# Order of scores and turned probabilities in the attention steps of a clustered attention with two MLP layers

### What does this kernel compute?

```python
q_assign = np.argmax(np.einsum('bhsd,hcd->bhsc', q_n, c_n), axis=-1)   # B, H, S, D = 2, 8, 768, 64
k_assign = np.argmax(np.einsum('bhsd,hcd->bhsc', k_n, c_n), axis=-1)
mask = q_assign[:, :, :, None] == k_assign[:, :, None, :]
scores = np.where(mask, scale * np.matmul(q, k.transpose(0, 1, 3, 2)), -1e9)
attn = np.exp(scores - np.max(scores, axis=-1, keepdims=True))
attn = attn / (np.sum(attn, axis=-1, keepdims=True) + 1e-09)
out = np.matmul(attn, v)
...
h = x @ w_in;  g = np.maximum(h, 0.0) + np.log1p(np.exp(-np.abs(h)));  x = g @ w_out   # 1536 x 512 x 2048
h = x @ w_in2; g = h * np.clip(h + 3.0, 0.0, 6.0) / 6.0;               y = g @ w_out2
```

### Which lines change?

In each step the call that turns the probabilities of tile g now stands behind the scores of tile g + 2 and their extras. In the last two steps, which have no scores to compute, it stands ahead of the dense layer's first product, as before.

```diff
             for n in range(NH):
                 for j in range(NT):
                     g = NT * n + j
-                    turn_probs(g)
                     if g + 2 < TILES:
                         if n + 2 < NH and j < 2:
                             score(g + 2, extra=lambda: similarities(n + 2, j))
...
                         else:
                             score(g + 2)
-                    else:
+                    turn_probs(g)
+                    if g + 2 >= TILES:
                         pe.wait_ge(x_lo_ready, PAIRS // 2)
                         first_product(0, 0, g + 2 - TILES, g + 2 - TILES)
                     if j >= HALF_TILES:
```

### Where does the old version spend its time?

The page is one execution under the profiler, slowest core; times in us unless marked ns, Lnnn a source line. Parts: engine busy times, 40 slices in busy tenths (PEclk is TensorE's granted clock), DMA queues, the critical chain, the costliest instruction groups (busy, mean ns, idle before and its releaser), DMA issues.

```text
span 812.9 us, 12600 instructions
## 1 busy us (share of the span) xinstructions
PE 784.5 (97%) x3945; PEld 659.3 (81%) x3945; DVE 460.4 (57%) x849; ACT 332.0 (41%) x621; POOL 397.4 (49%) x323
## 2 busy tenths in 40 slices
PE   6899999998999999999999999999999999999997
PEld 5788898887888877877888788878888888888885
DVE  3588889888688454454444544464444444444442
ACT  2487887877688423342333333331111211121111
POOL 2535666657487175444444345444444444444441
PEclk9699999999899999999999999999999999999999
DMA  7176767868762432323223223322323423324301
GB/s 201 53 184 148 183 165 167 185 151 231 171 137 54 134 94 88 103 78 104 80 101 103 77 80 101 104 78 103 104 80 101 156 81 100 104 80 154 103 26 53
DMA packets 53244, 93.46 MB, mean 115 GB/s; under 512 B 9680, under 2 KB 16336, under 8 KB 53200
## 3 DMA queue, kind: packets, MB, share of 16 engines
q1 hardware_dynamic: 52944, 92.32, 40.5%
q10 hardware_dynamic: 256, 0.59, 0.3%
HBM read 64.52 MB, written 4.77 MB: 85 GB/s over the span
## 4 chain that ended last, share of the span: by engine, by line
PE 86%; ACT 3%; issue 3%; DVE 2%; DMA 2%; SPq 2%; POOL 1%; ACTq 0%; DVEq 0%; POOLq 0%
PE pt_ps L960 24%; PE s_ps L941 11%; PE s_ps L943 11%; PE s_ps L942 10%; PE o_ps L960 8%; PE pt_ps L910 7%; PE o_ps L928 6%; PE s_ps L894 4%; PE s_ps L896 3%; ACT probs L591 2%; PE s_ps L865 2%; DMA oh_dram<-oh_rows 1%; DVE neg_max L747 1%; DMA ka<-oh_dram 1%; ACT tops_t L575 1%
## 5 line engine op out<-in xcount | busy, mean ns | idle before, releaser
L542 POOL TENSOR_TENSOR w_in_lo<-w_in_raw,w_in_hi 128x512 fp32r<-128x512 f32 x92 | 119.0, 1293 | 292.7 <-DVE w_out_hi L769 292.7
L941 PE MATMUL s_ps<-x_hi,w_in_hi 128*128 128x512 f32 (+1 forms) x384 | 151.6, 395 | 5.6 <-POOL w_out_lo L543 4.4
L943 PE MATMUL s_ps<-x_hi,w_in_lo 128*128 128x512 f32 (+1 forms) x384 | 151.2, 394 | 0.0
L942 PE MATMUL s_ps<-x_lo,w_in_hi 128*128 128x512 f32 (+1 forms) x384 | 150.1, 391 | 0.0
L653 ACT ACTIVATE act_b<-s_ps,three 128x512 f32<-128x512 f32 x48 | 33.1, 690 | 221.0 <-PE s_ps L943 221.0
L543 POOL TENSOR_TENSOR w_out_lo<-w_out_raw,w_out_hi 128x512 fp32r<-128x512 f32 x92 | 119.7, 1301 | 0.0
L821 DVE SCALAR_TENSOR_TENSOR hid_f<-act_b,s_ps 128x512 f32<-128x512 f32 x48 | 33.0, 688 | 138.8 <-ACT act_b L653 138.8
L753 DVE TENSOR_TENSOR p_lo<-pt_ps,p_hi 128x512 fp32r<-128x512 f32 x144 | 97.0, 682 | 23.6 <-ACT p_hi L600 21.9
L819 DVE SCALAR_TENSOR_TENSOR hid_f<-s_ps,act_b 128x512 f32<-128x512 f32 x48 | 33.2, 692 | 133.9 <-ACT act_b L648 133.9
L600 ACT ACTIVATE p_hi<-pt_ps 128x512 fp32r<-128x512 f32 x144 | 85.8, 597 | 51.7 <-PE pt_ps L910 51.3
L747 DVE TENSOR_REDUCE neg_max<-s_ps 128x1 f32<-128x768 f32 x96 | 91.0, 948 | 8.2 <-PE s_ps L896 8.2
(11 more groups left out here) (114 smaller groups left out, 1401.3 us busy)
## 6 DMA issues: line engine op xcount, KB each, us to landing
w_in_raw<-in_w_in SPq DMA_DIRECT2D x96, 256.0 KB, 2.6
w_out_raw<-in_w_out SPq DMA_DIRECT2D x96, 256.0 KB, 2.9
qk_raw<-in_qk SPq DMA_DIRECT2D x16, 384.0 KB, 3.6
v_raw<-in_v SPq DMA_DIRECT2D x16, 192.0 KB, 4.0
qa<-qk_hi SPq DMA_DIRECT2D x16, 192.0 KB, 3.4
qb<-qk_hi SPq DMA_DIRECT2D x16, 192.0 KB, 3.6
inv_all<-inv_dram SPq DMA_DIRECT2D x16, 192.0 KB, 3.8
o_low<-o_sb SPq DMA_DIRECT2D x16, 192.0 KB, 3.2
```

The lines of the kernel that those rows point to most:

```text
L542: pool.tensor_tensor(w_in_lo[:, s], w_in_raw[:, s], w_in_hi[:, s].bitcast(f32), ALU.subtract).then_inc(wl_ready, 1)
L941: pe.matmul(h_ps[j], w_in_hi[:, j, d], hi, start=d == 0, stop=False)
L942: pe.matmul(h_ps[j], w_in_hi[:, j, d], lo, start=False, stop=False)
L943: last = pe.matmul(h_ps[j], w_in_lo[:, j, d], hi, start=False, stop=d == DT - 1)
```

### What were the times without the change?

| what | value |
|---|---|
| median of 3 runs | 813.28 us (812.43 to 813.54) |
| profiled execution, its own time | 814.69 us |
| its span | 812.9 us |
| PE busy | 784.5 us, 97% of the span |
| ScalarE (ACT) busy | 332.0 us, 41% |
| VectorE (DVE) busy | 460.4 us, 57% |
| first to last exponential of the attention | 25.2 to 262.5 us |
| PE in 120 to 160 us | 39.35 of 40 us busy, granted clock 1.00 |
| PE in 200 to 240 us | 36.22 of 40 us busy, granted clock 0.91 |
| largest wait of PE from 60 to 260 us | 3.1 us, once, for the DMA ka<-oh_dram |
| six similarity matmuls (line 865), at 190.32 us | 0.75 us |

### What was predicted before the run?

The attention chain, with the scores now inside, was to set the pace: 3.1 us a step against 2.455, 61 us in some 94 steps. 813.3 + 61 - 3 gives about 872 us, range 850 to 892.

### What happened to the run time?

New time over old: 1.0855, so slower.

The kernel takes 882.99 us after the change (median of 4 runs, 880.98 to 883.89) against 813.39 us before (4 runs, 812.43 to 813.54): 69.6 us more, a ratio of 1.0855 (95% interval 1.0834 to 1.0876). The profiled execution after has a span of 882.1 us, 69.2 us more than before.

The account below looks back on a forecast made before the run.

Parts of the forecast that it names:

- this chain: Attention: exponential, turn, copy, next exponential, 2.0 us with 0.26 us of slack; the change puts 0.77 us of scores inside.
- The plain step: Attention step without similarities after the change: 2.0 + 0.1 + 0.77 = 2.87 us.
- The extras: Similarities going with the scores in attention, about 0.75 us in two steps of six, bringing the step to 3.1 us.
- The step before: Attention step in the kernel before the change: 2.455 us, from twenty steps taking 49.1 us.
- The DMA wait that slower steps absorb: The one DMA wait of 3.1 us, which slower steps may absorb; counted as 3 us less.
- a fall of the clock: Worse case: the granted clock falls in the new gaps, taking the time beyond the range; no separate chance given.

### Why was the prediction right, and where its sizes were off?

**The cause.** In each step the change put the scores of the tile two ahead between an exponential and the turn (the six transposes) of its probabilities. ScalarE takes the next exponential only behind the copy of that turn, so the scores, 0.80 us, and whatever goes with them, became part of a loop that runs once a step: 2.97 us from one exponential's end to the next in a step without similarities, link by link in the trace. TensorE, which had set the pace at 14.6 us a head of six steps, now waits for the exponential, and a head takes 19.1 us. The number that shows it: with the changed order of TensorE kept, but the exponentials on ScalarE moved ahead of the copies (and the maxima on VectorE ahead of the subtractions), the kernel took 826.9 us in place of 883.0; with the maxima alone moved it stayed at 881.0. So 56 of the 69.6 us hang on the order of ScalarE together with that of VectorE, and VectorE's alone is worth nothing. The 56 are a net figure: with TensorE's order of before, the same orders of the other two engines took 843.7 us, 30 more than before. The other 13.5 us over the 813.4 of before are not split further by a run; in that kernel TensorE is busy for 39.4 of 40 us, a head takes 15.3 us, 0.7 more than before, and the first head 2.2 more.

The prediction named this chain, said that it had only 0.26 us of slack beside 0.77 us moved in, and gave 872 us, in a range of 850 to 892 (the terms as written, 813.3 + 61 - 3, make 871.3). Measured were 883.0. The Trainium skill, "Perfetto Trace Analysis", section "Tensor Engine Instruction (MATMUL, LD_WEIGHTS)", states that ScalarE's queue is strictly first in, first out; the trace agrees: in a step after the change, the maximum had ended at 193.80, and the exponential that needed it started at 194.62, behind the copy that had waited for the turn.

**The plain step**, the chain of 2.1 us from the trace before with 0.77 of scores moved in, was forecast at 2.87 us on average. Measured: 2.98 with a copy of four turned blocks, about 2.75 with one of two (2.81 less 0.06 for finding the assignments); mean 2.86. That term was right.

**The extras were mis-sized.** The prediction added 0.25 us a step for the similarities alone and called the sum 3.1. A head of 19.1 us is 3.18 a step, so the extras come to 0.32: similarities 0.69 twice a head, turning and finding assignments 0.12 and 0.06, and two small ScalarE operations that stand between copy and exponential and delay it by 0.16 and 0.26 (from copy to exponential 0.65 and 0.76 us there, 0.49 elsewhere), which the prediction did not count. That is 0.07 to 0.08 us in 95 steps, some 7 us of the 11 that were missing.

**The step before** was taken as 2.455 us from twenty steps that were not whole heads; ten undisturbed heads give 14.6 us, 2.43 a step. Two more us.

**The DMA wait that slower steps absorb** was put at 3 us. The longer steps did absorb it, and more: before, heads 11 to 13 took 50.1 us, 6.3 more than three undisturbed ones; after, they took 57.3, three times 19.1.

**The first head was left out.** It lost 8.1 us (17.3 to 25.4), where each undisturbed head lost 4.5. Windows of the kernel after, then two of the kernel before:

```profile
30.00:35.00 5.00, 3.86 (x16) 3.26 (x15) 1.98 (x4) 1.48 (x3) 1.96 (x2) 0.50 0.00 0
...
40.00:45.00 5.00, 4.30 (x17) 4.11 (x18) 2.73 (x4) 2.61 (x6) 0.00 (x0) 0.50 0.27 57
...
50.00:55.00 5.00, 4.27 (x30) 3.55 (x28) 2.91 (x5) 3.54 (x8) 0.00 (x0) 1.00 0.09 35
```

```profile
30.00:35.00 5.00, 5.00 (x23) 4.81 (x22) 2.66 (x7) 2.08 (x4) 1.80 (x1) 0.50 0.00 0
35.00:40.00 5.00, 4.45 (x31) 3.93 (x30) 4.87 (x7) 3.92 (x8) 0.00 (x0) 0.95 0.07 17
```

After the change the granted clock is 0.50 (1.2 GHz) from 25 to 45 us, with TensorE at work for 3.8 to 4.3 of each 5 us; before the change it was back at 0.95 between 35 and 40 us, after TensorE had worked for 5.00 of the 5 us from 30 to 35. At the low level the two pieces of the scores take 0.99 and 0.84 us, later 0.59 and 0.52. With the scores in the loop, these slower pieces stand in it too. The Trainium skill, "TensorE: Matmul & The Clock Gate", part 1, names the same two levels, 1.2 and 2.4 GHz; the windows of this case agree, with 0.50 and 1.00. Whether the gaps of the new order kept the clock low is not shown: with TensorE's order of before and only the orders of ScalarE and VectorE changed, TensorE also worked for 5.00 of the 5 us from 30 to 35, and a piece of the scores at 39.84 us still took 0.99 us. The prediction had put a fall of the clock outside its range; in the steady heads there was none (1.00 from 80 to 320 us).

Sum: 95 x 0.75 = 71, and 4 in the first head, less 6 in heads 11 to 13 and 1 in the last ones, and 2 behind the attention: 70 us, beside the 69.2 between the two profiled executions.

### What carries over to other kernels?

When two pieces of work on one engine wait for the same event, put first the piece whose result the loop waits for, and find it by following the other engines' program orders, not only the data: here the turned block was needed before the next exponential only because a copy stood ahead of it in ScalarE's queue. A busy share of 98% (39.35 of 40 us on TensorE before) does not make the order in a queue harmless; compare the slack of the second loop (here 0.26 us) with what is moved into it (0.80). And the better order is no property of one queue: with the exponentials ahead of the copies, scores first took 826.9 us and turn first 843.7.

### What was not expected of the hardware?

The granted clock in the windows does not always go with the durations, and here the reason lies in the record. In the changed kernel with VectorE's maxima alone moved ahead of its subtractions, the windows from 25 to 45 us show a clock of 1.00, and yet the scores took as long as in the kernel whose windows show 0.50. From its timeline:

```profile
40.71 0.99 PE L894 MATMUL s_ps<-ka,qa 112*128 112x512 f32 x2
41.49 0.84 PE L896 MATMUL s_ps<-kb,qb 96*128 96x512 f32 x2
44.34 0.61 PE L894 MATMUL s_ps<-ka,qa 112*128 112x512 f32 x2
44.78 0.52 PE L896 MATMUL s_ps<-kb,qb 96*128 96x512 f32 x2
```

The clock records in that run's trace begin only at 43.91 us, with 1.00, and the windows print 1.00 for time that no record covers. The durations change between 41.49 and 44.34 us, where that first record lies. So a 1.00 ahead of the first record says nothing, and the durations tell where the matmuls ran slowly.

A matmul of the output product also starts its successor later when it follows the turn (0.26 us from 194.06 to 194.32 in the kernel after) than when the same product follows another of its kind (0.18, from 194.32 to 194.50).
